# Copying q's high and low part to the other 64 partitions by one transfer on GpSimd's queue

### What is the reference?

```python
scores = 1.0 / np.sqrt(64) * np.matmul(q, k.transpose(0, 1, 3, 2))
scores = cap * np.tanh(scores / cap)
attn = np.exp(scores - scores.max(-1, keepdims=True))
attn = attn / (attn.sum(-1, keepdims=True) + 1e-09)
o = np.matmul(attn, v)                       # (4, 12, 448, 64)
x = o.transpose(0, 2, 1, 3).reshape(1792, 768)
h = x @ w_in                                 # 768 x 2048
g = np.where(h > 0, h, np.exp(np.minimum(h, 0)) - 1)
out = g @ w_out                              # 2048 x 768
```

### What does the change do?

`q_his` and `q_los` become the two halves of one buffer `q_pair`. From head 13 on ScalarE and VectorE write them on partitions 0 to 63 alone; one transfer on GpSimd's queue copies both to partitions 64 to 127, once `q_lo_ready` has come, and the scores wait for that transfer (`q_copied`). The transfer of head n+1 is issued at the head of GpSimd's step n; the four transfers of the denominators, whose order is kept, are spread over the steps, two after the copy in a step. Heads 0 to 12 are doubled as before.

```diff
-        q_his = [sb(f"q_his{i}", [P, S], F32R) for i in range(2)]
-        q_los = [sb(f"q_los{i}", [P, S], F32R) for i in range(2)]
+        q_pair = [sb(f"q_pair{i}", [P, 2, S], F32R) for i in range(2)]
...
+        q_his = [q_pair[i][:, 0, :] for i in range(2)]
+        q_los = [q_pair[i][:, 1, :] for i in range(2)]
...
                     if n < H:
                         pe.wait_ge(q_doubled, n + 1)
+                    elif n == H:
+                        pe.wait_ge(q_hi_ready, n + 1)
                     else:
-                        pe.wait_ge(q_hi_ready, n + 1)
+                        pe.wait_ge(q_copied[i], 16 * ((n - H + 1) // 2))
...
                 last = nc.scalar.copy(q_his[i][0:D, :], turned[0:D, 0:S])
-                if n >= H:
+                if n == H:
                     last = nc.scalar.copy(q_his[i][D:P, :], turned[0:D, 0:S])
...
-                for rows in (slice(0, D), slice(D, P)):
+                for rows in (slice(0, D), slice(D, P)) if n <= H else (slice(0, D),):
                     last = nc.vector.tensor_sub(q_los[i][rows, :], turned[0:D, 0:S],
                                                 q_his[i][0:D, :].bitcast(F32))
...
+            def copy_q(n):
+
+                pool.wait_ge(q_lo_ready, n + 1)
+                pool.dma_start(q_pair[n % 2][D:P, :, :].bitcast(F32),
+                               q_pair[n % 2][0:D, :, :].bitcast(F32)).then_inc(q_copied[n % 2], 16)
...
             for b in range(1, B):
-                for j in range(COMPACT):
-                    p = b * PAIRS + j
-                    store_den(compact_of(p))
-                    load_compact(compact_of(p))
-                    store_compact(compact_of(p))
-                    load_recips(p)
+                for h in range(H):
+                    j = h // 2 - 1
+                    if b * H + h + 1 < TOTAL:
+                        copy_q(b * H + h + 1)
+                    if 0 <= j < COMPACT:
+                        r = compact_of(b * PAIRS + j)
+                        if h % 2 == 0:
+                            store_den(r)
+                            load_compact(r)
+                        else:
+                            store_compact(r)
+                            load_recips(b * PAIRS + j)
```

More of the change, by code:

```diff
@@ L174, in attention_feed_forward @@
         q_doubled = sem("q_doubled")
+        q_copied = [sem(f"q_copied{i}") for i in range(2)]
         scores_ready = sem("scores_ready")
```

### What does the profiler show before the change?

The page is one execution under the profiler, slowest core; times in us unless marked ns, Lnnn a source line. Parts: engine busy times, 40 slices in busy tenths (PEclk is TensorE's granted clock), DMA queues, the critical chain, the costliest instruction groups (busy, mean ns, idle before and its releaser), DMA issues.

```text
span 686.5 us, 9367 instructions
## 1 busy us (share of the span) xinstructions
PE 667.3 (97%) x3223; PEld 588.6 (86%) x3223; DVE 545.6 (79%) x876; ACT 473.7 (69%) x653; POOL 65.5 (10%) x99
## 2 busy tenths in 40 slices
PE   7999899999899999999999999999999999999997
PEld 5665798977889899999889999999999999999996
DVE  4898999999999999989899899999999885443000
ACT  6999699998988558888878657888888532331000
POOL 4423100011011000010111000001111100000000
PEclk9999999999999999999999999999999999999999
DMA  6355377787797759889766558889774527887663
GB/s 152 78 153 156 96 260 260 231 278 251 243 290 252 249 188 246 222 218 298 197 201 220 158 168 228 241 230 264 226 217 166 182 93 234 237 268 249 236 209 61
DMA packets 144575, 144.28 MB, mean 210 GB/s; under 512 B 93560, under 2 KB 118544, under 8 KB 138384
## 3 DMA queue, kind: packets, MB, share of 16 engines
q1 hardware_dynamic: 140368, 140.45, 68.2%
q0 software_dynamic: 2304, 2.89, 1.7%
q10 hardware_dynamic: 1856, 0.34, 0.3%
HBM read 112.90 MB, written 30.76 MB: 209 GB/s over the span
## 4 chain that ended last, share of the span: by engine, by line
PE 59%; issue 23%; DMA 9%; DVE 6%; ACT 2%; POOL 1%; SPq 0%; POOLq 0%; DVEq 0%; ACTq 0%
PE acc_ps L498 14%; PE acc_ps L499 14%; PE acc_ps L500 14%; PE o_ps L452 4%; DMA den_rows<-den_sb 4%; DMA recip_rows<-recip_compact 4%; PE s_ps L437 2%; PE s_ps L431 2%; PE o_ps L473 2%; PE o_ps L477 2%; DMA denom<-recip_rows 1%; POOL denom L1082 1%; DVE prob_lo L814 1%; DVE q_los L787 1%; DMA qk_nat<-in_k 1%
## 5 line engine op out<-in xcount | busy, mean ns | idle before, releaser
L498 PE MATMUL acc_ps<-x_hi,w_pair 128*128 128x448 f32 x379 | 139.4, 368 | 1.8 <-DVE e_sb L919 1.8
L498 PE MATMUL acc_ps<-g_hi,w_pair 128*128 128x448 f32 x384 | 140.7, 366 | 0.0
L499 PE MATMUL acc_ps<-g_lo,w_pair 128*128 128x448 f32 x384 | 140.5, 366 | 0.0
L500 PE MATMUL acc_ps<-g_hi,w_pair 128*128 128x448 f32 x384 | 140.2, 365 | 0.0
L499 PE MATMUL acc_ps<-x_lo,w_pair 128*128 128x448 f32 x379 | 138.7, 366 | 0.0
L500 PE MATMUL acc_ps<-x_hi,w_pair 128*128 128x448 f32 x379 | 138.5, 365 | 0.0
L661 ACT ACTIVATE prob<-s_ps,tanh_scale 112x896 f32<-112x896 f32 x78 | 78.3, 1004 | 22.8 <-PE s_ps L437 22.1
L664 ACT ACTIVATE prob<-prob,cap_sb 112x896 f32<-112x896 f32 x84 | 87.8, 1046 | 2.7
L717 ACT ACTIVATE e_sb<-acc_ps 128x448 f32<-128x448 f32 x64 | 34.6, 540 | 76.1 <-PE acc_ps L500 59.0
L814 DVE TENSOR_TENSOR prob_lo<-prob,prob_hi 112x896 fp32r<-112x896 f32 x72 | 78.0, 1084 | 1.6 <-ACT prob_hi L672 1.6
L498 PEld LDWEIGHTS acc_ps<-x_hi,w_pair 128*128 128x128 f32 x379 | 71.2, 188 | 9.3 <-DVE w_pair L939 2.9
(11 more groups left out here) (90 smaller groups left out, 1001.4 us busy)
## 6 DMA issues: line engine op xcount, KB each, us to landing
w_pair<-w_split SPq DMA_DIRECT2D x48, 768.0 KB, 5.5
w_pair<-w_split SPq DMA_DIRECT2D x36, 1024.0 KB, 5.3
w_split<-w_pair SPq DMA_DIRECT2D x16, 768.0 KB, 5.3
w_split<-w_pair SPq DMA_DIRECT2D x12, 1024.0 KB, 7.4
qk_nat<-in_q SPq DMA_DIRECT2D x72, 112.0 KB, 4.7
qk_nat<-in_k SPq DMA_DIRECT2D x70, 112.0 KB, 4.9
w_raw<-in_moe_w_in SPq DMA_DIRECT2D x16, 384.0 KB, 4.0
w_raw<-in_moe_w_out SPq DMA_DIRECT2D x12, 512.0 KB, 4.8
```

Source lines behind the costliest of these rows:

```text
L498: nc.tensor.matmul(acc[:, 0:S], wh, rows_hi(a), start=first and a == 0, stop=False)
L499: nc.tensor.matmul(acc[:, 0:S], wh, rows_lo(a), start=False, stop=False)
L500: last = nc.tensor.matmul(acc[:, 0:S], wl, rows_hi(a), start=False, stop=final and a == blocks[-1])
```

### How fast was the old version?

| what | value |
| --- | --- |
| median of three runs | 690.65 us |
| the profiled execution's own time, and its span | 688.34 us, 686.5 us |
| TensorE (PE) busy, granted clock | 667.3 us (97%), 1.0 of full speed |
| VectorE (DVE) busy | 545.6 us (79%) |
| ScalarE (ACT) busy | 473.7 us (69%) |
| GpSimd (POOL) busy | 65.5 us (10%) |
| L787, subtraction for `q_los`, one of two passes | 617 ns median, x84 |
| L649, ScalarE's second copy of `q_his`, 85 to 250 us | 525 ns mean, x12 |
| `denom<-recip_rows` on GpSimd's queue, 112 KB, issue to landing | 4.8 us median, x24 |
| the queue's other three transfers, 3.5 KB each | 4.0 to 4.2 us median, x12 each |

### What was expected?

After 100 us TensorE was taken to bound the kernel; 22 us of stalls in three rounds less 6 us won make 16 us, from 690.65 to 706 us, range 690 to 724.

### What happened to the run time?

The kernel now needs 3.4% more time.

The changed kernel takes 713.88 us, the median of four runs (709.99 to 715.4), against 690.01 us for the kernel before on the same chip: a ratio of 1.0343, 95% interval 1.0293 to 1.0393, so slower by about 24 us. The profiled execution took 715.4 us, with a span of 713.2 us.

The account below looks back on a forecast made before the run.

Parts of the forecast that it names:

- TensorE bounds; the relief can win up to 7 us, I take 6.: First overlapped round: one VectorE subtraction and one ScalarE copy less per step cut TensorE's waits by up to 7 us.
- The copy needs 5.4 us with its issue and the low part is 5.5 us ahead of the product: just enough.: Between q's low part and the next head's first score product: 5.4 us of transfer just fits 5.5 us of room.
- It also stands behind the other transfers of the in-order queue; the two copies looked at land 4.6 us late.: On GpSimd's queue at two successive heads: the denominators' transfers delay the copy, which lands 4.6 us late each time.
- A stall lets VectorE and ScalarE catch up; 7 to 8 us a round, 22 us in three.: TensorE's stalls in a round do not add in full but come back: 7 to 8 us a round, 22 us in three.
- The way to the other side: Catching up brings low part and queue forward 4.6 us once, no stall returns: 685 us; faster by over 0.5% had 0.13.
- Contention: Rival from the experiments: the copies' extra 8 MB slow weight fetches or other transfers, time above 700 us; no chance given.

Follow-up runs that it names:

- the relief alone: Changed kernel, q still written only on partitions 0 to 63, without the copy and its wait, GpSimd's queue as in the kernel before: 679.37 us, ratio 0.9869.

### Why was the prediction right, and where its sizes were off?

The forecast was 706 us, slower, range 690 to 724; measured were 713.88 us, against 690.01 before. Direction and main reason held, and the loss was larger than the 16 us forecast: 24 us.

**The main cause.** The copy of q lies on TensorE's path, from VectorE's low part to the next head's first score product, and it does not fit there, for two reasons of about the same size. The copy stands on GpSimd's in-order queue behind transfers of the denominators that wait for earlier ones to land. And the transfer by itself, 5.2 us in the median (2.6 to 10.3), is as long as the room in the short steps; all nine stalls stand behind copies that took 6.3 us or more, and in each the product starts within 0.15 us of the landing. TensorE, which had no wait there in the overlapped rounds, now stood still for 26.2 us at the scores. With the copy and its wait left out, and the queue's other transfers back in their former places, the kernel took 679.37 us (ratio 0.9869); with the copy moved ahead of those transfers it took 697.03 us (1.0111). So of the copy's cost of 4.7%, 2.3% (about 16 us) is the blocked queue and 2.4% (about 17 us) the transfer's own length with its wait, each to within some 4 us by the intervals. The trace of the changed kernel gives nearly the same: if each of the nine copies had been issued 0.3 us after its low part and nothing else had moved, by an estimate from its times 10 us of the 26.2 would be left; 11.2 us were measured with the copy first.

**"TensorE bounds; the relief can win up to 7 us, I take 6."** Right: 1.3%, about 9 us, with the relief alone, and 6 us lies inside what the interval allows (6 to 12). TensorE's waits over the whole span fell from 14.9 to 6.3 us in that run, the one for the low sum of the probabilities from 6.1 us in five places to 1.9 us. That a subtraction of 0.62 us less in a step can do this, because on an engine busy 48.32 of 50 us the lateness builds up over several steps, is likely and not shown.

**"The copy needs 5.4 us with its issue and the low part is 5.5 us ahead of the product: just enough."** The length was right in the median, but a tie in the medians was taken as no loss, and the copies spread from 2.6 to 10.3 us. With the copy first in the queue, one that stood behind nothing was issued at 341.78, took 6.5 us to land, and the product started at 348.33, with 3.0 us of stall. The Trainium skill, page "DMA: Bandwidth & Descriptors", section on the anatomy of one DMA on the GpSimd path, gives a fit of 2.0 us plus the bytes over 436 GB/s, an estimate of 2.5 us for these 224 KB. The trace agrees for its fastest copies, 2.6 us, and not for the median, 5.2 us; the core's DMA engines moved 214 GB/s in the mean over the span. A reader of the page alone would have found the transfer's length harmless.

**"It also stands behind the other transfers of the in-order queue; the two copies looked at land 4.6 us late."** Held. At the first of the two places GpSimd waited 5.78 us for the denominators to land, the copy was issued 4.16 us after its data were ready, and TensorE stood still for 5.88 us. At the next head, where another 4.6 us had been counted, there was no stall: the first had set TensorE back, and that copy landed in 3.3 us. In the trace after, only 11 of 35 copies found the queue waiting for them, and 34 of 35 when they came first.

**"A stall lets VectorE and ScalarE catch up; 7 to 8 us a round, 22 us in three."** The forecast of stalls that neither add in full nor vanish was right: 26.2 us measured, 6.8, 9.6 and 9.8 us in the three rounds. This term was 4 us short.

**The way to the other side, "the catching up happens once and the time ends at 685 us".** It did not: nine stalls in three rounds, up to 5.9 us.

**What was left out.** After long stalls the granted clock fell. From the chain of the kernel after, at the longest stall:

```profile
334.45 0.37 PE acc_ps L503
334.82 0.37 PE acc_ps L504
335.20 0.37 PE acc_ps L505
...
339.93 0.20 PE acc_ps L503
340.13 0.21 PE acc_ps L504
340.34 0.20 PE acc_ps L505
```

The same products follow each other every 0.37 us and then every 0.20 us, that is at 1.2 GHz and at 2.4 GHz; the slow stretch, from 332.65 to about 338.1, holds 5.4 us of products that take about half of that at the full clock. The Trainium skill, page "TensorE: Matmul & The Clock Gate", section on the clock gate, says that the half-rate clock is the idle state and activity releases it; the trace agrees. All such stretches together are at most 12.1 us (0.017 of 713), and the prediction's sum has no term for them. How much of that reaches the end stays open. With 14 products added ahead of the scores in each of five heads the mean clock rose from 0.983 to 0.994 and the ratio only fell from 1.0343 to 1.0336, but three of the five groups, 8.5 us, ran after the copy had landed, as plain added work, so that run can't tell the clock's price.

**The sum.** The forecast was 22 us of stalls less 6 us of relief. In the traces the span grew by 26.7 us (686.5 to 713.2): 26.2 us of stalls at the scores, less 10.0 us of TensorE's other waits (14.9 before, 4.9 after), plus 10.3 us by which the same 3223 products took longer (667.3 and 677.6 us), which is 26.5 us. So the stalls and the waits won back were each sized 4 us too small, which cancels, and by this account the forecast fell short by the longer time of the products, where it had no term. Whether that time would come back with a full clock is what stays open. By times of runs, 33 us for the copy less 9 for the relief is 24.

Contention was the rival: 35 transfers of the same size in the same places, to a spare buffer in DRAM that TensorE does not wait for, left the time at 689.61 us (ratio 1.0013, interval 0.9988 to 1.0037). With the wait, and both halves written by the engines as well, the time was 718.85 us (1.0424). So it is the wait and not the traffic that costs.

### What carries over to other kernels?

A copy taken off two busy engines is no gain when it comes back as a transfer between a producer and the engine that bounds the kernel: measure the room from the producer's end to the consumer's start in the shortest step, and hold it against issue, the slow landings (here 6.3 to 10.3 us, where the median was 5.2) and everything the same in-order queue may be waiting for at that moment. If a queue is shared, put the transfer that the bounding engine waits for ahead of every wait for a landing; here that order alone gave back 16 us of 33. And count a stall of the bounding engine once, since the others catch up in it, but expect it to come back in each round.

### What was not expected of the hardware?

- 3.5 KB could take as long as much larger transfers on that queue: the stored denominators landed in 5.2 us in the median in the changed kernel, the 224 KB copy in 5.2 us (the other two kinds of 3.5 KB transfers in 4.4 and 2.9 us).
- A stall's length did not tell whether the granted clock would fall. It fell after all five stalls of 3.4 us and more in the changed kernel, and stayed at 1.00 after one of 3.0 us with the copy moved ahead. But it fell also after one of 2.1 us (0.79 and 0.87 in the two slices of 5 us from 195 us on). Nor did what TensorE had run: the kernel before and the one with the copies to a spare buffer both have, between 169 and 174 us, the same two waits of 0.8 and 2.3 us with one product between them. The two slices of 5 us from 170 us on show 1.00 and 1.00 in the first, 0.86 and 0.80 in the second:

```profile
170.00:175.00 5.00, 2.06 (x11) 1.67 (x12) 4.78 (x7) 4.89 (x6) 0.75 (x2) 1.00 1.11 374
175.00:180.00 5.00, 5.00 (x26) 4.59 (x25) 4.51 (x8) 4.85 (x8) 0.57 (x1) 1.00 1.10 339
...
170.00:175.00 5.00, 2.40 (x9) 1.92 (x10) 4.80 (x7) 4.88 (x7) 0.00 (x0) 0.86 1.07 384
175.00:180.00 5.00, 5.00 (x22) 4.53 (x21) 4.79 (x10) 4.85 (x8) 0.57 (x1) 0.80 1.11 362
```

- Adding 14.2 us of products to TensorE, the engine that bounds the kernel, did not make it slower that these runs resolve (ratios 1.0343 and 1.0336), though only 5.7 us of them ended inside stalls; in the trace the products at a faster clock and shorter waits outweighed the rest.
